# Two key blocks of the first mixing chunk interleaved by d, with filler products ahead of them

## The edit

The first chunk is taken out of PE's loop. In it the blocks f = 0 and f = 1 are filled side by side: for each d, three products into each of the two banks as soon as slice d is there. PE also waits there for three of the four sums of the last rows' products (`y_t_set`), since one of them is read out of the bank of f = 1. Behind the products of the last rows PE issues eight filler products of 128x512 into a bank of `bank_b`. The other engines' programs are unchanged.

```diff
-            def keep_busy(times):
+            def keep_busy(times, bank=bank_t[:, 1, :]):
 
                 for n in range(times):
-                    mm(bank_t[:, 1, :], w_hi[0][:, 0:P], w_hi[0][:, 0:512], start=True, stop=True)
+                    mm(bank, w_hi[0][:, 0:P], w_hi[0][:, 0:512], start=True, stop=True)
...
-            def chunk(c, last_chunk):
-                for f in range(FK):
+            def chunk(c, first, last_chunk):
+
+                def k_part(f, d):
+                    return three(bank_a[:, f % 2, 0:CT], [wk_cols(w, d, f) for w in (w_hi[0], w_lo[0])],
+                                 [x[:, d, :] for x in (x_hi, x_lo)], d == 0, d == DK - 1)
+
+                if first:
+                    for d in range(DK):
+                        pe.wait_ge(w_split[d], E + 1)
+                        pe.wait_ge(mix_lo_set, d + 1)
+                        if d == 0:
+                            pe.wait_ge(y_t_set, DK - 1)
+                        for f in range(2):
+                            last = k_part(f, d)
+                            if d == DK - 1:
+                                last.then_inc(k_done, 1)
+                for f in range(2 if first else 0, FK):
                     if f >= 2:
                         pe.wait_ge(k_relu, c * FK + f - 1)
                     for d in range(DK):
                         if f == 0:
-                            pe.wait_ge(w_split[d], E + 1)
                             pe.wait_ge(mix_lo_set, c * 2 * DK + d + 1)
-                        last = three(bank_a[:, f % 2, 0:CT], [wk_cols(w, d, f) for w in (w_hi[0], w_lo[0])],
-                                     [x[:, d, :] for x in (x_hi, x_lo)], d == 0, d == DK - 1)
+                        last = k_part(f, d)
                     last.then_inc(k_done, 1)
...
                 pe.sem_inc(y_turned, CH)
+                pe.wait_ge(first_set, DK)
+                pe.wait_ge(w_split[0], E + 1)
+                keep_busy(8, bank_b[:, 1, :])
 
             first_chunk()
-            with pe.Fori(0, CHUNKS - 1) as c:
-                chunk(c, False)
-            chunk(CHUNKS - 1, True)
+            chunk(0, True, False)
+            with pe.Fori(1, CHUNKS - 1) as c:
+                chunk(c, False, False)
+            chunk(CHUNKS - 1, False, True)
```

## The computation

```python
x = attention(q, k, v)                        # (2, 768, 512)
x = moe(x, w_gate, w_local, w1, w2)           # one of 8 experts per token
x_prev = x shifted by one token, zero at the start of a batch row
xk = mu_k * x + (1.0 - mu_k) * x_prev
xr = mu_r * x + (1.0 - mu_r) * x_prev
k = np.maximum(xk @ w_k, 0.0)                 # 512 -> 1024
v = k * k @ w_v                               # 1024 -> 512
r = 1.0 / (1.0 + np.exp(-(xr @ w_r)))
out = r * v
```

## Where the time went without the edit

| | us |
|---|---|
| time, median of 3 runs | 560.8 (560.43 to 561.76) |
| profiled execution: its own time | 563.88 |
| its span | 562.2 |
| busy in the span: PE / VectorE / ScalarE / GpSimd | 520.2 / 341.0 / 259.0 / 194.7 |

### Its profile

How to read it: one execution, slowest core, us unless ns; L and a number is a source line. 1 busy time by engine, 2 the same in 40 slices (tenths; PEclk the granted TensorE clock), 3 DMA queues, 4 the chain that set the end, 5 groups by cost and what they waited for, 6 DMA issues and landing times.

```text
span 562.2 us, 9218 instructions
## 1 busy us (share of the span) xinstructions
PE 520.2 (93%) x2898; PEld 435.8 (78%) x2899; DVE 341.0 (61%) x630; ACT 259.0 (46%) x547; POOL 194.7 (35%) x216
## 2 busy tenths in 40 slices
PE   8799999987569999999989989978999999999997
PEld 7587888874457888787867867856988988988986
DVE  3378777753883224755784883288438648638781
ACT  3475766633052225462762862477443443433320
POOL 6146002520051114544663772260414414314400
PEclk9799999998679999999999999997999999999999
DMA  9977645861046112837595696120100300300101
GB/s 161 256 184 165 132 109 164 280 239 63 1 143 232 56 37 80 298 137 250 180 322 207 218 322 253 49 94 2 56 1 0 112 0 0 112 0 1 57 2 56
DMA packets 71859, 70.72 MB, mean 126 GB/s; under 512 B 51008, under 2 KB 51024, under 8 KB 71824
## 3 DMA queue, kind: packets, MB, share of 16 engines
q1 hardware_dynamic: 66016, 54.80, 32.2%
q0 software_dynamic: 3824, 12.35, 6.3%
q10 hardware_dynamic: 1984, 3.15, 1.8%
HBM read 58.74 MB, written 11.54 MB: 125 GB/s over the span
## 4 chain that ended last, share of the span: by engine, by line
PE 70%; DVE 14%; ACT 6%; issue 5%; SPq 2%; DMA 1%; DVEq 1%; ACTq 0%
DVE w_lo L1275 7%; PE bank_a L1627 7%; PE bank_a L1629 7%; PE bank_a L1628 7%; PE bank_c L1627 5%; PE bank_c L1629 5%; PE bank_c L1628 5%; PE bank_b L1629 4%; PE bank_b L1627 4%; PE bank_b L1628 4%; PE bank_b L1480 4%; ACT w_hi L887 4%; PE bank_c L1494 3%; PE bank_c L1493 3%; PE bank_t L1470 2%
## 5 line engine op out<-in xcount | busy, mean ns | idle before, releaser
L1275 DVE TENSOR_TENSOR w_lo<-mix_w,w_hi 128x1024 fp32r<-128x1024 f32 x50 | 81.2, 1669 | 2.6 <-ACT w_hi L887 2.6
L887 ACT ACTIVATE w_hi<-mix_w 128x1024 fp32r<-128x1024 f32 x64 | 64.6, 1054 | 28.9 <-DVEq L1268 21.1
L807 ACT ACTIVATE region<-region,neg_max 128x256 f32<-128x256 f32 (+1 forms) x96 | 46.3, 483 | 35.2 <-DVE neg_max L1056 35.1
L1627 PE MATMUL bank_c<-w_hi,hid_hi 128*128 128x512 f32 x128 | 52.8, 412 | 3.0 <-DVE hid_lo L1292 3.0
L1627 PE MATMUL bank_a<-w_hi,xe_hi 128*128 128x512 f32 x128 | 52.6, 411 | 3.1 <-DVE xe_lo L1279 3.1
L1629 PE MATMUL bank_a<-w_hi,xe_lo 128*128 128x512 f32 x128 | 51.0, 398 | 0.0
L1628 PE MATMUL bank_a<-w_lo,xe_hi 128*128 128x512 f32 x128 | 50.8, 397 | 0.0
L1080 DVE COPY region<-bank_b 128x512 f32<-128x512 f32 (+1 forms) x48 | 30.9, 645 | 32.6 <-PE bank_b L1480 30.6
L1629 PE MATMUL bank_c<-w_hi,hid_lo 128*128 128x512 f32 x128 | 50.0, 391 | 0.0
L1628 PE MATMUL bank_c<-w_lo,hid_hi 128*128 128x512 f32 x128 | 49.9, 390 | 0.0
L772 POOL TENSOR_TENSOR region<-region 128x384 f32<-128x384 f32 x32 | 28.0, 876 | 62.6 <-ACT region L974 56.9
(11 more groups left out here) (292 smaller groups left out, 1263.1 us busy)
## 6 DMA issues: line engine op xcount, KB each, us to landing
mix_w<-in_moe_w SPq DMA_DIRECT2D x64, 512.0 KB, 5.1
region<-in_q SPq DMA_DIRECT2D x16, 192.0 KB, 3.6
region<-in_k SPq DMA_DIRECT2D x16, 192.0 KB, 4.0
region<-in_v SPq DMA_DIRECT2D x16, 192.0 KB, 2.9
x_rows<-x_tok POOLq DMA_DIRECT2D x4, 768.0 KB, 5.7
out<-region SPq DMA_DIRECT2D x12, 256.0 KB, 2.1
region<-y_tokens ACTq DMA_DIRECT2D x9, 256.0 KB, 2.9
mix_w<-in_moe_w_k SPq DMA_DIRECT2D x4, 512.0 KB, 5.1
```

The costliest lines, as they stand in the source:

```text
L807: nc.scalar.activation(src, src, ACT.Exp, bias=neg_max[:, c:c + 1], scale=-1.0, accum_out=row_sum[:, c:c + 1]).then_inc(probs_ready, 1)
L887: nc.scalar.activation(w_hi[s][:, piece(n)], raw[:, piece(n)], ACT.Copy).then_inc(w_hi_split, 1)
L1275: tt(w_lo[s][:, piece(n)], raw[:, piece(n)], w_hi[s][:, piece(n)], ALU.subtract).then_inc(w_split[n], 1)
L1627: mm(out, lhs[0], rhs[0], start=first, stop=False)
```

## Measured

The edit hardly moved the run time (+0.36%).

| | before | after |
|---|---|---|
| median, us | 561.02 (20 runs, 558.23 to 564.03) | 563.38 (20 runs, 559.8 to 566.31) |
| profiled execution: its own time / span, us | 563.88 / 562.2 | 563.14 / 561.4 |

The changed kernel is slower: ratio 1.0036, 95% interval 1.0019 to 1.0054, that is 2.0 us, between 1.1 and 3.0 (2.4 by the two medians). The two profiled spans do not show it, since single executions of one kernel lie further apart than the two kernels do. What the change did is read at the seam.

A forecast was written before the change was run, and what follows sets the result against it. ScalarE's program order, not PE, was taken to bound the start of the third block. Direct terms summed to 0; a low-clock stretch costing 1.5 to 1.7 us over 560.8 gave 562.3 us, range 560.7 to 563.6.

The forecast's parts named there:

- The two blocks end earlier, and that gains nothing, since ScalarE copies weights first and takes the relu after.: First two key blocks: end some 4 us earlier, off the path; third block still starts near 392.1; direct terms 0.
- The idle grows to about 4.8 us.: PE ahead of the third key block: done near 387.3, it idles until 392.1, about 4.8 us.
- A low stretch of 2.9 us or more follows and costs 1.5 to 1.7 us.: PE's clock at 1.2 GHz after the idle: costs half its length, if most of it falls behind 392.1.
- The forecast sum: Whole kernel: 562.3 us predicted, direct terms 0 plus the clock's cost; 560.8 us if the clock costs nothing.
- two in a row: Two low-clock stretches in succession on PE after the idle, costing about 3 us.
- Before, the price was paid where it was hidden.: Kernel before the change: the low-clock price was paid ahead of 392, where it was hidden.
- The strongest way to the other side, the clock staying up.: PE's clock stays at 2.4 GHz or falls only inside the idle: 560.8 us; no separate chance given.

## Review

### Why the prediction was right

The main cause of the 2.0 us (ratio 1.0036, 1.0019 to 1.0054): PE finishes the first two key blocks earlier, idles 4.31 us for ScalarE's relu in place of 0.79, and the clock then falls to 1.2 GHz under the third block, whose twelve products take 3.58 us instead of 2.01. In the eight profiles taken of these kernels 170.1 us remain from the start of the third block to the end of the span wherever the clock held there, and 171.4, 171.4 and 172.2 us in the three where it fell. With 16 filler products in that idle the changed kernel took 561.3 us, against 563.38 without them and about 561 before the change.

- *The two blocks end earlier, and that gains nothing, since ScalarE copies weights first and takes the relu after.* Right. In both kernels the third block starts 0.52 us after the first relu starts. With nothing but that order turned round, the relus ahead of the copies, and fillers keeping PE busy, the time fell to 559.29 us, 2.0 us below the 561.3 us with the fillers alone; the third block started 1.89 us earlier against the mixing chain.
- *The idle grows to about 4.8 us.* Measured 4.31 us, and 4.54 us in a second profile of the changed kernel. In the second the blocks kept pace with the slices, but their last product ended 1.44 us behind the last slice (386.09 + 0.34 against 384.44 + 0.55), where the prediction had allowed about 1.2. In the first they did not keep pace: the eight fillers, which were to run while PE waits, ran in part at 1.2 GHz (2.90 us for the eight, from 378.51 on), and the first product waited for them until 381.25, though its slice was there at 379.87 + 0.55 = 380.42. It cost nothing, being ahead of the same relu.
- *A low stretch of 2.9 us or more follows and costs 1.5 to 1.7 us.* The size fits one profile and is too small for the other. Over the first 16 products from the start of the third block, the kernel before takes 2.71 us from first start to last; the changed kernel took 4.27 us in one execution (1.56 more; 3.4 us at the low clock) and 4.97 us in another (2.26 more; 6.8 us at it, of which part lay in the idle). The 2.9 us were read too short even for the stretch that they were taken from: in the profile of the kernel before the fall starts in a row that the prediction left out.

```profile
376.00:378.00 2.00, 1.16 (x3) 0.82 (x4) 0.78 (x5) 0.00 (x0) 1.10 (x1) 0.88 0.15 57
```

With it (0.12 / 0.50 x 2.00 = 0.48 us) the stretch is 0.48 + 2.00 + 0.92 = 3.4 us, as long as the shorter one measured. The forecast sum, 1.5 us over the 560.8 us it started from, took one short stretch as the likely case and named two in a row, at about 3 us, as the other; the ratio says 2.0, between 1.1 and 3.0. The mechanism was right; that the number came this near owes something to luck, since the stretch was taken from one place in one execution, and its length changes from one execution to the next.
- *Before, the price was paid where it was hidden.* Seen in the profile of the kernel before, where the two blocks run at a granted clock of 0.50 from 386 to 390. It does not hold of every execution: with the interleaving but without the eight fillers, one profile had the clock at 1.00 under the same blocks. So the kernel before may pay now and then too; no run here shows how often, and it was not counted.
- *The strongest way to the other side, the clock staying up.* That is what the two kernels with 16 fillers in the idle did, and they came out at 1.0004 (0.9975 to 1.0033) and 0.9988 (0.9955 to 1.0020).

The eight fillers ahead of the blocks, meant for the clock, are not what costs: without them the interleaving alone took 563.05 us, 1.0029 (1.0002 to 1.0056). Whether they cost or save anything by themselves stays open: with them alone, in the old order, the ratio was 1.0014 (0.9989 to 1.0039).

The Trainium skill, on its page "TensorE: Matmul & The Clock Gate", section "HAM oscillation — how this bites in real kernels", tells of the same pattern: a burst of products, a wait, and the next burst starting at half rate. The profile agrees, with a granted clock of 0.50 on the first products behind the 4.31 us idle.

### What to carry to other kernels

Before making an engine finish earlier, look at what its next instruction waits for. If another engine's program order sets that start, the gain becomes idle time, and on PE idle time can be paid for in the clock of what follows; fillers belong in the idle right ahead of the work that counts. Reordering the engine that is waited for was worth 2.0 us here (561.3 to 559.29); no change to PE's program alone brought the time clearly below that of the kernel before.

### What the runs showed of the hardware

- The fall of the clock trails the idle. In one profile of the changed kernel PEclk is 1.00 over all of 386 to 390, while PE does nothing, and 0.50 when the products have started again; in the other it is 0.80 from 388 to 390, so there the fall came late in the idle. A row with no work and a clock of 1.00 is no sign that the clock will hold.
- Idles did not end alike. One of 4.31 us was followed by 3.4 us of low clock, one of 4.54 us by 6.8 us. One of 3.06 us ahead of the third block (the eight fillers alone) was followed by full clock, while in the same profile one of 3.1 us ahead of the last rows' products was followed by a clock of 0.50 (376 to 378). The length of the idle alone does not tell what follows. The Trainium skill says in "TensorE: Matmul & The Clock Gate", section "Part 1: The HAM clock gate (the "warmup" mystery)", that the number of slow products at the start of a kernel varies from run to run of the same kernel; the two profiles of the changed kernel show the like in the middle of one, with 10 and 15 products at half rate at the start of the third block.
- The clock also fell without a long idle. In the profile of the kernel before, PE's longest wait from 380 to 386 was 1.23 us, and still the clock fell and stayed low for 1.68 + 4.00 + 1.16 = 6.8 us (from the rows of 384 to 392, those of 386 to 390 at 0.50 throughout):

```profile
382.00:384.00 2.00, 0.98 (x4) 0.67 (x5) 1.79 (x5) 1.43 (x4) 0.00 (x0) 1.00 0.00 0
384.00:386.00 2.00, 1.72 (x6) 1.09 (x5) 1.90 (x4) 1.68 (x4) 0.00 (x0) 0.58 0.00 0
...
390.00:392.00 2.00, 1.32 (x5) 0.84 (x3) 1.61 (x3) 2.00 (x4) 0.00 (x0) 0.71 0.01 4
```

It ended ahead of the third block, whose products ran at full clock, so it cost that execution nothing behind it.
